# Value products in runs of three k-tiles, and mask rows on GpSimd's DMA queue

**Profiler page.** How to read it: one execution, slowest core, us unless ns; L and a number is a source line. 1 busy time by engine, 2 the same in 40 slices (tenths; PEclk the granted TensorE clock), 3 DMA queues, 4 the chain that set the end, 5 groups by cost and what they waited for, 6 DMA issues and landing times.

```text
span 505.2 us, 8872 instructions
## 1 busy us (share of the span) xinstructions
PE 473.0 (94%) x2988; PEld 355.5 (70%) x2989; DVE 337.8 (67%) x794; ACT 269.8 (53%) x550; POOL 40.7 (8%) x58
## 2 busy tenths in 40 slices
PE   5499899999999999999999967999999999999994
PEld 2176566767667666675666635998989898989893
DVE  2077577767768777779777584858586776768641
ACT  2067466665666656665666442737364554647330
POOL 7100000000000000000022040010100000010101
PEclk9989899999999999999999979999999999999998
DMA  5858355595566759735624227375755748393300
GB/s 135 191 121 199 70 127 125 171 215 161 124 148 189 169 131 325 183 129 121 189 102 147 91 85 273 114 272 195 249 205 208 250 153 307 109 346 105 144 1 28
DMA packets 59213, 83.44 MB, mean 165 GB/s; under 512 B 29936, under 2 KB 32752, under 8 KB 59185
## 3 DMA queue, kind: packets, MB, share of 16 engines
q1 hardware_dynamic: 56624, 75.55, 51.8%
q0 software_dynamic: 2560, 7.52, 4.3%
HBM read 47.24 MB, written 16.81 MB: 127 GB/s over the span
## 4 chain that ended last, share of the span: by engine, by line
PE 82%; DVE 6%; SPq 4%; DMA 4%; issue 1%; POOL 1%; ACT 1%; POOLq 0%; DVEq 0%; ACTq 0%
PE score_ps L1021 18%; PE score_ps L1036 18%; PE score_ps L878 14%; PE pv_ps L906 13%; PE pT_ps L891 10%; DMA hi_mask<-mask_rows 2%; SPq L264 2%; PE prep_ps L848 2%; PE prep_ps L918 2%; PE prep_ps L838 2%; DVE negmax L618 2%; PE pT_ps L1006 1%; PE prep_ps L919 1%; SPq L268 1%; DVE probsT L632 1%
## 5 line engine op out<-in xcount | busy, mean ns | idle before, releaser
L618 DVE TENSOR_REDUCE negmax<-score_ps 128x1 f32<-128x768 f32 x96 | 91.8, 956 | 61.0 <-PE score_ps L878 57.8
L466 ACT ACTIVATE probs<-score_ps,exp_bias,exp_scale 128x768 f32<-128x768 f32 x96 | 95.3, 992 | 10.6 <-DVE exp_bias L622 4.5
L478 ACT ACTIVATE probsT<-pT_ps 128x384 f32<-128x384 f32 x96 | 47.0, 490 | 84.5 <-PE pT_ps L891 83.4
L906 PE MATMUL pv_ps<-probsT,v_in 128*64 128x384 f32 x384 | 82.5, 511 | 0.7 <-ACT xT_half L486 0.7
L891 PE MATMUL pT_ps<-ident,probs 128*128 128x128 f32 x576 | 79.4, 274 | 2.4 <-DVE probsT L632 2.3
L891 PEld LDWEIGHTS pT_ps<-ident,probs 128*128 128x128 f32 x576 | 68.8, 142 | 8.0 <-issue 5.0
L878 PE MATMUL score_ps<-hi_mask 128*128 128x384 f32 x192 | 60.4, 396 | 9.1 <-POOLq L398 6.7
L878 PEld LDWEIGHTS score_ps<-hi_mask 128*128 128x128 f32 x192 | 29.5, 194 | 54.8 <-issue 54.8
L545 ACT ACTIVATE w_hi<-w_raw 128x512 fp32r<-128x512 f32 x64 | 40.0, 625 | 35.1 <-PE score_ps L1036 35.1
L632 DVE COPY probsT<-pT_ps 128x384 f32<-128x384 f32 x96 | 52.9, 551 | 2.1 <-PE pT_ps L891 2.1
L1036 PE MATMUL score_ps<-w_hi,h_hi 128*128 128x512 f32 x128 | 51.0, 399 | 0.0
(11 more groups left out here) (131 smaller groups left out, 612.8 us busy)
## 6 DMA issues: line engine op xcount, KB each, us to landing
w_raw<-in_moe_w SPq DMA_DIRECT2D x16, 2048.0 KB
dispatch<-zero_row SPq DMA_DIRECT2D x6, 1028.0 KB, 5.5
lo_hi<-low_high SPq DMA_DIRECT2D x15, 384.0 KB, 4.7
lo_hi<-high_low SPq DMA_DIRECT2D x15, 384.0 KB, 6.0
slots<-dispatch SPq DMA_DIRECT2D x8, 514.0 KB, 3.7
q_in<-in_q SPq DMA_DIRECT2D x32, 96.0 KB, 2.6
k_in<-in_k SPq DMA_DIRECT2D x16, 192.0 KB, 3.1
v_in<-in_v SPq DMA_DIRECT2D x8, 384.0 KB, 3.9
```

The costliest lines, as they stand in the source:

```text
L466: act.activation(probs[:, t % NP, :].rearrange("p (a c) -> p a c", a=2), score_ps[t % 2][:, :, 0:HALF], ACT.Exp, bias=exp_bias[:, t:t + 1] ...
L478: act.activation(probsT[:, j // JH, h, JH:J, (j % JH) * P:(j % JH + 1) * P], pT_ps[1][:, 0:HALF].rearrange("p (a c) -> p a c", a=JH), ACT. ...
L618: ve.tensor_reduce(negmax[:, t:t + 1], score_ps[t % 2][:, :, 0:HALF], AX.XY, ALU.max, negate=True).then_inc(s.max_done, 1)
L906: last = pe.matmul(pv_ps[D * h:D * h + D, 0:HALF], v_in[:, par, h, kt, :], probsT[:, half, h, kt, :], start=(kt == 0), stop=(kt == J - 1))
```

**Timings so far.**

| | before |
|---|---|
| time of the profiled kernel, three executions | 508.45, 508.66, 510.49 us |
| span of the profiled execution | 505.2 us |
| mean granted TensorE clock | 0.979 |
| PE busy | 473.0 us (94%) |
| DVE busy | 337.8 us (67%) |
| ACT busy | 269.8 us (53%) |
| POOL busy | 40.7 us (8%) |
| chain that ended last: PE, DVE, SPq, DMA | 82%, 6%, 4%, 4% |

**Computes.**

```python
q_bits = (einsum('bhsd,dk->bhsk', q, proj) > 0); k_bits = the same of k      # 6 bits
mask   = q_bucket[:, :, :, None] == k_bucket[:, :, None, :]
scores = where(mask, q @ k.T / sqrt(64), -1e9)
attn   = softmax(scores)                 # over 768 keys
x      = (attn @ v), heads side by side  # (1536, 512)
logits = x @ w_gate; e = argmax(logits); gate = softmax(logits)[e]
# each token goes to a slot of its expert, as long as there is room (capacity)
out    = gate * (relu(x_slot @ w1[e]) @ w2[e])
```

**Modification.** Of the six value k-tiles of a half, three are now done in one go: in steps 1 and 10 (half 0), 4 and 7 (half 1). The two hash parts are both in step 5. The mask rows of pairs 1 to 7 are issued by GpSimd, with waits of their own; those of pair 0 stay as they were but count on another semaphore.

```diff
@@ sync
-            def move_masks(par, n=8):
+            def move_masks(par, n):
                 for dst, src in mask_moves(par)[0:n]:
-                    sp.dma_start(dst, src).then_inc(s.masks_moved, 16)
+                    sp.dma_start(dst, src).then_inc(s.first_masks, 16)
 
             def prepare(i, par, qk=True):
...
                 load_v(i, par)
-                sp.wait_ge(s.masks_done, i + 1)
-                move_masks(par)
                 if qk:
                     load_qk(i + 2, par)
...
             load_v(1, 1)
-            sp.wait_ge(s.masks_done, 2)
-            sp.wait_ge(s.rows_zeroed, 2)
-            move_masks(1)
             load_qk(3, 1)
@@ gpsimd
-            gp.sem_inc(s.masks_moved, 2 * 16)
+
+            def move_masks(i, par):
+
+                gp.wait_ge(s.masks_done, i + 1)
+                for dst, src in mask_moves(par):
+                    gp.dma_start(dst, src).then_inc(s.masks_moved, 16)
+
+            for i in range(1, PAIRS):
+                move_masks(i, i % 2)
@@ vector
-                if warm:
-                    ve.wait_ge(s.masks_moved, i * MOVES)
+                if isinstance(i, int) and i == 1:
+                    ve.wait_ge(s.first_masks, 6 * 16)
+                    ve.wait_ge(s.parts_moved, MOVES)
+                elif warm:
+                    ve.wait_ge(s.masks_moved, i * MOVES - MOVES)
@@ tensor
                 if t == 0:
                     pe.wait_ge(s.parts_moved, i * MOVES + MOVES)
-                    pe.wait_ge(s.masks_moved, i * MOVES + MOVES)
+                    if isinstance(i, int) and i == 0:
+                        pe.wait_ge(s.first_masks, 6 * 16)
+                    else:
+                        pe.wait_ge(s.masks_moved, i * MOVES)
...
+            def value_run(i, half, kt0, par, warm):
+
+                for kt in range(kt0, kt0 + JH):
+                    values(i, half, kt, par, warm)
...
-                    if nxt and t < UNITS + 2:
+                    if nxt and t < UNITS:
                         prep_unit(i + 1, t, 1 - par, tails)
-                    if prev and t < 2:
-                        values(i - 1, 0, 4 + t, 1 - par, prev_warm)
-                    elif prev and t < 8:
-                        values(i - 1, 1, t - 2, 1 - par, prev_warm)
-                    elif t >= 8:
-                        values(i, 0, t - 8, par, warm)
+                    if nxt and t == UNITS + 1:
+                        prep_unit(i + 1, UNITS, 1 - par, tails)
+                        prep_unit(i + 1, UNITS + 1, 1 - par, tails)
+                    if prev and t == 1:
+                        value_run(i - 1, 0, JH, 1 - par, prev_warm)
+                    if prev and t == 4:
+                        value_run(i - 1, 1, 0, 1 - par, prev_warm)
+                    if prev and t == 7:
+                        value_run(i - 1, 1, JH, 1 - par, prev_warm)
+                    if t == 10:
+                        value_run(i, 0, 0, par, warm)
```

More of the change, by code:

```diff
@@ L186, in build_program @@
         names = """rows_zeroed const_g const_v const_d zeroed qk_even qk_odd v_loaded
-            prep_T high_ready low_ready bits_ps bits_sbuf masks_done first_moved parts_moved masks_moved scores_ready max_done bias_ready
+            prep_T high_ready low_ready bits_ps bits_sbuf masks_done first_moved first_masks parts_moved masks_moved scores_ready max_done bias_ready
             exp_done pT0 pT1 pT0_copied pT1_copied pv_done xT_ready tail_ps logits_read tail_read sums_ready
@@ L321, in _ @@
             fill(PAIRS - 3)
-            sp.wait_ge(s.masks_moved, PAIRS * MOVES)
+            sp.wait_ge(s.masks_moved, (PAIRS - 1) * MOVES)
             sp.wait_ge(s.pv_done, PAIRS * 2 - 2)
@@ L763, in _ @@
             ve.wait_ge(s.parts_moved, PAIRS * MOVES)
-            ve.wait_ge(s.masks_moved, PAIRS * MOVES)
+            ve.wait_ge(s.masks_moved, (PAIRS - 1) * MOVES)
             w1_low(0)
@@ L984, in _ @@
             pair(PAIRS - 1, 1, nxt=False, route=True)
[L985 to L994, removed]
+            transpose_probs(PAIRS - 1, TILES - 2, True)
+            transpose_probs(PAIRS - 1, TILES - 1, True)
+            value_run(PAIRS - 1, 0, JH, 1, True)
+            for kt in range(J):
+                if kt == J - 1:
+                    pe.wait_ge(s.pT0_copied, PAIRS * TILES)
+                    positions(2 * B - 2)
+                values(PAIRS - 1, 1, kt, 1, True)
+                if kt == 0:
                     tail(PAIRS - 1, 0, [(s.tail_read, PAIRS * 2 - 2)])
```

**After the run.** Slower: a run takes 0.68% more time than it did.

The changed kernel takes 512.71 us (median of six, 512.13 to 513.34) against 508.62 us before (506.60 to 510.49): a ratio of 1.0068, 95% interval 1.0046 to 1.0090, so it is slower by about 4 us. Of each kernel one execution was profiled, and these two differ by 5.4 us; the six times of the kernel before lie 3.9 us apart by themselves.

The account below looks back on a forecast made before the run. TensorE sets the pace in attention. The sum -2.3 - 7 x 2.3 + 7 x 2.7 + 2 is +2.5 us, nearer +0.5 if the runs absorb some VectorE backlog; predicted 509.0 us, range 503.0 to 514.0.

Parts of the forecast that it names:

- the wait at pair 1: Attention, pair 1's first scores: their 2.3 us wait for mask rows behind the parts on SyncE's queue should go.
- what it costs to move the mask rows: Mask rows on GpSimd's queue: five steps, some 12 us, to deliver the rest; no cost for the move in the sum.
- the expert stage: The stage with the expert products: untouched by the change, with no term in the sum.
- The gain of doing three k-tiles in one go: Attention, value products: a run adds at most 2.33 us instead of 2.91; four runs save about 2.3 us a pair.
- The loss to VectorE: Attention, steps 1, 3, 4, 7, 9, 10: waits for VectorE's probsT copy, 0.3 to 0.9 us each, 2.5 to 2.9 a pair.
- the routing: Attention, last two pairs: routing work on VectorE can add 2 us.

**Why the prediction was right about the time and missed the main cause.**

The forecast was 509.0 us, between 503 and 514, with no change by over 0.5%. It measured 512.71 against 508.62 us: inside the range, and slower by 0.68% (0.46 to 0.90), a little more than the half per cent.

With the mask rows of pairs 2 to 7 put back on SyncE's queue, and everything else as changed, the DRAIN took 3.50 us for 42 DMAs and the kernel 509.24 us, a ratio of 1.0016 (0.9988 to 1.0043) to before.

The DRAIN is the largest single term and not the only one. The new order of the value products also costs time, and taking away the wait at pair 1 gives time back. On the chip where the kernel before took 508.27 us, the new order alone took 512.29 us, with the DRAIN still at 2.85 us but that wait kept; the mask rows alone, moved in the old order, took 509.82 us, although attention became 3.23 us shorter.

- **The step that failed: what it costs to move the mask rows, put at nothing without a reason.** The sum had the gain of the wait at pair 1, asked whether GpSimd's queue would deliver in time, and called the expert stage untouched. It had no term for what a DMA on that queue costs later. Two such terms exist. The DRAIN took 2.85, 3.50, 7.48 and 7.48 us with 34, 42, 90 and 90 DMAs, some 83 ns each, and 7.42 us with 90 of which 56 moved only 64 bytes and came from a loop; so it goes by their number and not by bytes or code, nor in proportion to the queue's packets (1.1 to 1.7 ns each). And in the changed kernel, as with the masks alone on GpSimd, the last two indirect stores of tokens took 1.50 us each on GpSimd instead of 0.96, which makes most of 1.25 us between the end of attention and the first expert product. Why those are slower stays open: in a kernel that had 56 tiny DMAs on that queue in place of the mask rows only the first of the two was. The expert products themselves took the same, 186.47 against 186.48 us. The row of the DRAIN stood in the trace of before, with 2.85 us at the end of the span; that it grows with the DMAs one row could not show.

  The Trainium skill, VectorE: DVE Perf Modes, section "The DRAIN you can't avoid", tells the flush behind a VectorE operation from the DRAINs of the preamble and postamble, which it puts at about 12 ns, constant, on all five engines. At the end of the changed kernel SyncE's, ScalarE's and VectorE's are near that (13, 8 and 17 ns), but TensorE's took 3.06 us and GpSimd's 7.48 us. They carry a line of the kernel's own program, so whether they are the ones that the page means isn't shown.

- **The gain of doing three k-tiles in one go (a k-tile is one sixth of the product of the probabilities with the values, for half the queries), put at 2.3 us a pair if nothing waits: right.** A single k-tile had lengthened its step by 0.97 us. A run of three adds 2.28 us: from the transposes to the next score product 2.86 us pass, and 0.58 us in a step without values. At most 2.33 was forecast, and four runs save 2.5 us a pair.

  The Trainium skill, TensorEngine Tiling (Array Packing), "Key Properties", says that a change of the tiling mode drains TensorE. The value products use half-width weights (128x64) between full ones; that a run adds less than three single k-tiles fits this, but no run tells such a drain from another cost of the change.

- **The loss to VectorE, put at 2.5 to 2.9 us a pair of heads: right in kind and in size, but for the routing.** A pair has twelve steps, and TensorE and VectorE both work in each. Steps without values, of 1.4 us, became shorter than VectorE's work of a step (23.7 us busy over the twelve steps of pair 2, 2.0 us each). The transposes of pair 2 came late in just the six steps that were forecast, by 0.2 to 0.9 us, together 2.8 us. Pairs 2 and 3 came out 0.35 us longer (33.17 against 32.82), where 0.2 to 0.6 were forecast. The routing in the last two pairs was put at +2 us; from the start of pair 6 to the end of attention the kernel took 78.55 us against 77.98, so +0.6. Pair 4 took 1.1 us more, 0.8 more than its neighbours' loss, and why wasn't tried. In all the new order cost 2.2 to 2.7 us with the masks early, where 4.8 (seven pairs at 0.4, and 2) was summed.

- **The wait at pair 1, put at 2.3 us: too small.** With the masks alone moved, attention took 3.23 us less. Behind the idle time the granted clock had been 0.50 for some 3 us, and that went too: pair 1 took 32.86 instead of 34.26 us.

So attention as a whole came out 1.06 us shorter, where 0.5 to 2.5 us longer was forecast, and the 5.9 us that GpSimd's DRAIN (4.63) and its slower dispatch (1.25) add were not in the sum. That the time fell within the range is partly luck: the range is 11 us wide, and these errors have opposite signs.

**What to carry to other kernels.**

Count what a DMA costs on the queue that it is moved to, up to the last instruction: here 83 ns for each on GpSimd's, at the end of the program where nothing hides it; so move only those whose early arrival pays (pair 1's). Merging them into fewer DMAs should help too, but no run shows it. Before grouping work of the busiest engine, compare the steps that become shorter with the next engine's time per step: 1.4 us steps against VectorE's 2.0 us gave all of the 2.5 us a pair back. The combination that these terms favour, pair 1's masks alone on GpSimd and the old order, wasn't run; an estimate from the terms is 508.3 - 3.2 + 0.65, about 506 us. Look at the end of the span in the trace, behind the last busy instruction, as well as at the chain.

**What the runs showed of the hardware that was not expected.**

- GpSimd's final DRAIN takes 83 ns for each DMA that its queue issued in the whole program, also when these had landed hundreds of microseconds earlier: 2.85 us for 34, 3.50 for 42, 7.48 for 90. It is not in proportion to the queue's bytes or packets.
- 56 DMAs of 64 bytes on GpSimd's queue, one every 0.8 us, went along with a much later arrival of mask rows on SyncE's queue: TensorE waited 9.7 us for them instead of 2.3. How they hinder each other wasn't tried.
- An idle stretch of TensorE cost more than itself: after 2.3 us the clock was granted at 0.50 for some 3 us, and after 2.9 us, in the kernel with the new order alone, from 54 to 61 us. Idle time alone doesn't tell it: after 1.85 us idle ahead of the expert products the clock stayed at 1.00 before, and after 1.06 us, in the profiled execution with pair 1's masks alone on GpSimd, it fell to 0.50.
